# Four changes of order in a fused recurrent-attention, expert and gated-matrix kernel: row numbers, routing groups, state update and TensorE's tile order

### What does this kernel compute?

```python
# attention: B, H, S, D = 4, 8, 768, 48
for t in range(S):
    state = f[:, :, t, :, None] * state + np.einsum('bhd,bhe->bhde', k[:, :, t], v[:, :, t])
    y[:, :, t] = np.einsum('bhd,bhde->bhe', q[:, :, t], state)
...
# x = y as (3072 tokens, 384); experts: E = 8, F = 1024
noisy_logits = x @ w_gate + np.log1p(np.exp(x @ w_noise)) * noise
top2 = np.argpartition(-noisy_logits, 2, axis=1)[:, :2]
...
    h = np.maximum(x[mask] @ w1[e], 0.0)
    out[mask] += top2_w[mask, k, None] * (h @ w2[e])
...
# last stage, d_ff = 2048
h = x @ w_in
g = h - np.tanh(h)
return (g @ w_out).astype(np.float32)
```

### Which lines change?

The first two groups become 8 and 6 tiles. On VectorE, `new_state` now goes ahead of `route_places`; in tile 19, `route_rows` of group 1 goes ahead of the scalings of the last pair's keys and queries, and the queries are scaled in tile 20. On TensorE, state products follow the scores at once, and the transposed output and the logits of the tile before go ahead of the key-value products, which in the tile after a ranking also wait until the places have been read from the shared bank. On ScalarE, `keep_x` goes ahead of `shrinkage`, and `route_log` goes behind `keep_yT` where its group's last logits are made in that same tile.

```diff
--- before.py
+++ after.py
@@ -39,7 +39,7 @@
 UT = 2
 NU = NT // UT
 F_RING, QK_RING, V_RING = 3, 4, 3
-GROUPS = (7, 7, 4, 6)
+GROUPS = (8, 6, 4, 6)
 MOST = max(GROUPS)
 GROUP_AT = [sum(GROUPS[:i]) for i in range(len(GROUPS) + 1)]
 LAST = len(GROUPS) - 1
@@ -50,6 +50,7 @@
 RANKS_AT = {12: (0,), 18: (1,), 22: (2,)}
 ROWS_AT = {13: (0,), 19: (1,), 22: (2,)}
 MIX_AT = 23
+HELD_AT = 19
 FLAG_AT = 22
 FIRST_W_HIGH = {18: 0, 20: 1}
 FIRST_W_LOW = {21: (0,), 23: (1, 2)}
@@ -680,17 +681,21 @@
                     decay_log(w + 2)
                 if i + 1 < NT and keyed(i + 1):
                     key_rows(i + 1)
+                if i >= 1:
+                    keep_x(i - 1)
                 if odd and w + 2 < NU:
                     shrinkage(w + 2)
                 elif not odd and w + 3 < NU:
                     decay_exp(w + 3)
-                if i >= 1:
-                    keep_x(i - 1)
                 for q in FIRST_AT.get(i, ()):
-                    route_log(q, q)
+                    if GROUP_AT[q + 1] < i:
+                        route_log(q, q)
                 for q in RANKS_AT.get(i, ()):
                     route_exp(q, q)
                 keep_yT(i)
+                for q in FIRST_AT.get(i, ()):
+                    if GROUP_AT[q + 1] == i:
+                        route_log(q, q)
                 if i in FIRST_W_HIGH:
                     first_w_high(FIRST_W_HIGH[i])
 
@@ -1035,11 +1040,16 @@
 
             def attention(i):
                 scores(i)
+                if i % CHUNKS:
+                    from_state(i)
                 if i + 1 < NT and keyed(i + 1):
                     transpose_keys(i + 1)
-                if i % CHUNKS:
-                    from_state(i)
+                if i >= 1:
+                    transpose_y(i - 1)
+                    gates(i - 1)
                 if keyed(i):
+                    for q in RANKS_AT.get(i - 1, ()):
+                        pe.wait_ge(route_step, steps_before(q) + KEPT_STEPS)
                     done = key_values(i)
                     for q in RANKS_AT.get(i, ()):
                         done = ranks(q, q)
@@ -1048,9 +1058,6 @@
                         done = mm(pKV[:, R_FLAG:R_FLAG + 1], cst[:, C_ONES:C_ONES + P], beyond[:, :],
                                   start=True, stop=True)
                     done.then_inc(kv_ps, 1)
-                if i >= 1:
-                    transpose_y(i - 1)
-                    gates(i - 1)
                 within(i)
 
             def ranks(q, n, ps=pKV):
@@ -1170,6 +1177,7 @@
             for j in range(ROWS_WITHIN, M_TILES[0]):
                 m_rows(0, j)
             pe.wait_ge(state_ready, keyed_before(NT))
+            pe.wait_ge(route_step, steps_before(LAST - 1) + KEPT_STEPS)
             m_up_chunk(0)
             pe.wait_ge(g_ready, NT)
             m_up_chunk(1)
@@ -1346,25 +1354,31 @@
                 if i == 0:
                     scale_keys(1)
                     scale_queries(1)
-                if odd and w + 2 < NU:
+                if odd and w + 2 < NU and i != HELD_AT:
                     scale_keys(w + 2)
                 elif not odd and w + 2 < NU:
                     sum_up(w + 2)
                 if keyed(i):
-                    for q in RANKS_AT.get(i, ()):
-                        dve.wait_ge(kv_ps, keyed_before(i) + 1)
-                        route_places(q, q)
                     if i == FLAG_AT:
                         dve.wait_ge(kv_ps, keyed_before(i) + 1)
                         vec.tensor_copy(flag[:, :], pKV[:, R_FLAG:R_FLAG + 1]).then_inc(flag_ready, 1)
                         vec.tensor_copy(flag32[:, :], pKV[:, R_FLAG:R_FLAG + 1])
                     new_state(i)
-                if odd and w + 2 < NU:
+                    for q in RANKS_AT.get(i, ()):
+                        route_places(q, q)
+                if i == HELD_AT:
+                    for q in ROWS_AT[i]:
+                        route_rows(q, q)
+                    scale_keys(w + 2)
+                elif odd and w + 2 < NU:
                     scale_queries(w + 2)
+                elif i == HELD_AT + 1:
+                    scale_queries(w + 1)
                 if i >= 1:
                     keep_scores(i - 1)
                 for q in ROWS_AT.get(i, ()):
-                    route_rows(q, q)
+                    if i != HELD_AT:
+                        route_rows(q, q)
                 for q in FIRST_AT.get(i, ()):
                     route_first(q, q)
                 for q in FIRST_REST_AT.get(i, ()):
```

### Where does the old version spend its time?

The page is one execution under the profiler, slowest core; times in us unless marked ns, Lnnn a source line. Parts: engine busy times, 40 slices in busy tenths (PEclk is TensorE's granted clock), DMA queues, the critical chain, the costliest instruction groups (busy, mean ns, idle before and its releaser), DMA issues.

```text
span 1025.9 us, 15218 instructions
## 1 busy us (share of the span) xinstructions
PE 994.0 (97%) x6386; PEld 886.1 (86%) x6386; DVE 437.7 (43%) x854; ACT 339.7 (33%) x618; POOL 254.7 (25%) x158
## 2 busy tenths in 40 slices
PE   4999979999999999999999999999999999999998
PEld 3887859989999999999999998888888888888887
DVE  6899967222222223222222226534444344343332
ACT  6676624121221222222221225333333333333322
POOL 1003474202660705234060722201102011010000
PEclk9999989999999999999999999999999999999999
DMA  9998445431341333315041242101101011010000
GB/s 350 397 419 343 148 168 210 159 129 49 132 170 50 112 112 109 115 51 172 7 168 51 92 136 73 55 1 62 31 31 48 14 56 38 10 52 1 31 1 31
DMA packets 33483, 112.52 MB, mean 110 GB/s; under 512 B 4352, under 2 KB 17792, under 8 KB 28672
## 3 DMA queue, kind: packets, MB, share of 16 engines
q0 software_dynamic: 10032, 60.56, 16.5%
q1 hardware_dynamic: 23376, 50.91, 13.8%
HBM read 76.85 MB, written 34.60 MB: 109 GB/s over the span
## 4 chain that ended last, share of the span: by engine, by line
PE 90%; DVE 4%; issue 2%; POOL 1%; DMA 1%; ACT 1%; SPq 0%; DVEq 0%; ACTq 0%
PE bank L1092 22%; PE bank L1117 19%; PE bank L1142 19%; PE bank L1154 19%; PE bank L1074 2%; POOL expert_rows L539 1%; PE bank L981 1%; PE bank L1032 1%; PE bank L1113 1%; PE bank L1112 1%; PE bank L990 1%; DVE ft L1298 1%; PE bank L1019 1%; PE bank L1010 1%; DVE am L1342 1%
## 5 line engine op out<-in xcount | busy, mean ns | idle before, releaser
L1092 PE MATMUL bank<-dxs,slots 128*128 128x448 f32 (+1 forms) x1152 | 245.2, 357 | 3.4 <-issue 1.2
L1092 PEld LDWEIGHTS bank<-dxs,slots 128*128 128x128 f32 x1152 | 206.9, 189 | 13.3 <-issue 1.6
L1142 PE MATMUL bank<-dxs,slots 128*128 128x512 f32 x864 | 213.4, 392 | 0.2 <-DVE dxs L1778 0.2
L1563 DVE SCALAR_TENSOR_TENSOR g_lo<-bank,g_hi 128x384 fp32r<-128x384 f32 x128 | 71.3, 557 | 326.5 <-ACT g_hi L747 326.3
L1117 PE MATMUL bank<-slots,g_hi 128*128 128x384 f32 x768 | 196.1, 336 | 0.0
L1154 PE MATMUL bank<-g_hi,slots 128*128 128x512 f32 x576 | 192.7, 389 | 0.0
L1142 PEld LDWEIGHTS bank<-dxs,slots 128*128 128x128 f32 x864 | 160.6, 188 | 33.1 <-issue 0.6
L747 ACT ACTIVATE g_hi<-bank 128x384 fp32r<-128x384 f32 (+1 forms) x128 | 66.3, 518 | 355.7 <-PE bank L1113 189.2
L1117 PEld LDWEIGHTS bank<-slots,g_hi 128*128 128x128 f32 x768 | 139.6, 188 | 2.2
L1117 PE MATMUL bank<-slots,g_lo 128*128 128x384 f32 x384 | 129.0, 336 | 0.0
L1154 PEld LDWEIGHTS bank<-g_hi,slots 128*128 128x128 f32 x576 | 108.1, 188 | 22.4
(11 more groups left out here) (135 smaller groups left out, 891.6 us busy)
## 6 DMA issues: line engine op xcount, KB each, us to landing
raw_w<-w_all POOLq DMA_DIRECT2D x20, 1536.0 KB, 6.7
qk<-qk_t SPq DMA_DIRECT2D x11, 1024.0 KB, 9.6
expert_rows<-raw_w POOLq DMA_DIRECT2D x6, 1536.0 KB, 11.3
xg<-expert_rows SPq DMA_DIRECT2D x16, 576.0 KB, 4.2
expert_outs<-d_out SPq DMA_DIRECT2D x48, 192.0 KB, 2.0
vt<-v_pad SPq DMA_DIRECT2D x12, 512.0 KB, 13.8
ft<-f_t SPq DMA_DIRECT2D x11, 512.0 KB, 8.2
out<-d_out SPq DMA_DIRECT2D x18, 256.0 KB, 2.1
```

The lines of the kernel that those rows point to most:

```text
L1092: done = mm(pDH[s % 2][:, 0:n], slots[:, at:at + P], x_part[:, i % 2, k, 0:n], start=q == 0 and k == 0, stop=q == 2 and k == DK - 1)
L1142: done = mm(pDH[s % 2][:, :], slots[:, at:at + P], x_part[:, b % 2, k, :], start=n == 0 and k == 0, stop=n == 2 and k == DK - 1)
L1563: done = vec.scalar_tensor_tensor(g_lo[:, s % 2, 0:whole], pDH[s % 2][:, 0:whole], 0.0, g_hi[:, s % 2, 0:whole].bitcast(F32), ALU.max, ALU ...
```

### How long did it take before?

| | |
|---|---|
| time, median of 3 | 1028.57 us (1027.59 to 1029.11) |
| time of the profiled execution | 1027.64 us |
| its span, first to last instruction | 1025.9 us |
| mean granted TensorE clock | 0.991 |
| busy: TensorE / its weight loads | 994.0 us (97%) / 886.1 us (86%) |
| busy: VectorE / ScalarE / GpSimd | 437.7 (43%) / 339.7 (33%) / 254.7 us (25%) |
| TensorE's share of the chain that ended last | 90% |

### What was expected?

TensorE was taken as the bound, idle 7.2 us before the first expert rows and then almost always busy. A 4.7 us shorter chain plus 1 us of clock, attention at nothing, gave 5.7 us: 1022.8 us, between 1019.5 and 1026.0.

### Faster or slower?

Change in run time: +0.19%.

The changed kernel takes 1029.97 us (median of 17), the kernel before 1028.26 us (median of 17): a ratio of 1.0019, with a 95% interval of 1.0012 to 1.0026, so about 1.7 us slower. The prediction was 1022.8 us. The profiled execution took 1029.67 us, with a span of 1028.0 us.

What follows compares the result with a forecast made beforehand.

Steps and rivals of the forecast that it cites:

- The stop that was named: TensorE, done with the 24 tiles, stands idle 7.2 us until the first expert rows land.
- the chain of group 1's scatters: On GpSimd, up to the first expert rows: shortened by 4.7 us together, which fits into TensorE's idle 7.2 us.
- The earlier place of the row numbers: VectorE, tile 19: row numbers no longer behind two scalings and a wait; about 2 us of 3.3 us counted.
- Two fewer scatters: GpSimd, group 1: 12 scatters instead of 14 at 1.34 us each, saving 2.7 us.
- what starts it sooner should come off the end: TensorE after the first expert rows: almost always busy, so an earlier start should shorten the whole; 4.7 us counted.
- Inside attention ... I set these to nothing, give or take 2 us: VectorE and TensorE nearly balanced: earlier state and output copy give time, group 0's later logarithm costs; net nothing, within 2 us.
- The prediction's risk sentence: VectorE's backlog makes tile 19 come 7 us late, using up the gain: about 1031 us; chance of slower 0.05.
- The gain that was predicted for a shorter stop in clock (1 us): TensorE's first 27 matmuls: a shorter stop costs less clock; 1 us counted of 1.8 us.

### Why was the prediction wrong?

The main cause of the measured outcome: two things together. Starting the matrix work earlier runs into a second stop of 2.4 to 2.8 us, behind the load of the second expert's weights, and TensorE's new tile order makes attention longer (2.85 us in all). With TensorE's order put back and ScalarE's weight copies moved out of the way, the rest of the change takes 1024.29 us against 1028.24 for the kernel before; either remedy alone gives 1028.10 (the order) and 1028.02 us (the copies). The changed kernel takes 1029.97 us.

- *The stop that was named is real, and the earlier rows do shorten it.* The prediction had 4.7 us off the chain of group 1's scatters, which ends TensorE's 7.2 us of idle time behind attention. With TensorE's order put back, the rows land 3.75 us sooner than before. The earlier place of the row numbers gives 2.1 us of this, the size that was counted: the first scatter comes 3.3 us sooner after the start of tile 19 (6.6 us against 9.9), and tile 19 comes 1.25 us later. In the changed kernel, where VectorE's state update waits 0.95 us for the later key-value products, it comes 2.1 us sooner after that start (7.8 us), as reasoned, but the tile comes 1.8 us later. Two fewer scatters give 1.2 us instead of 2.7: twelve of them take 16.3 us from the first start to the last, not 11 steps of 1.34, as three of them now take 1.55 to 1.90 us beside VectorE.
- *The step that failed: "what starts it sooner should come off the end", because TensorE is almost always busy from there on.* Its busy share said that it did not wait before, not that it could run any sooner. With the order put back the first products started 3.7 us sooner, and 20 us later nothing of it was left: TensorE waited 2.8 us for the low half of the second hidden chunk (128 hidden values, of which ScalarE makes a high and VectorE a low half) and then ran nine products in 3.25 us, against 1.86 before. ScalarE takes its instructions in order, and the copy of the second expert's weights stands ahead of that chunk. The weights are asked for only behind the scatters of group 2. With group 1 out of the way 3.7 us earlier, group 2's scatters began 3.25 us sooner, and would have begun 0.4 us sooner still had they not waited for their row numbers. But its eight scatters took 12.8 us instead of 10.3, with three of them, not one, now beside VectorE's subtractions (read from the trace, not tested by an edit), so the request moved only from 154.20 to 153.45 us. The wait of 1.0 us at this place in the trace of before was the sign: two chains ended there within about a microsecond of each other, and the prediction followed one.
- *That this stop took the gain* is shown by taking it away. With the four weight copies two chunks later, the kernel with the order put back fell from 1028.10 to 1024.29 us, and the changed kernel from 1029.97 to 1028.02. The same edit in the kernel before gave 1028.90 us against 1028.24, no gain in the time. In the profiled executions it shortens the stretch from the first 27 products of the expert stage to the next branch in TensorE's program by 3.6, 3.5 and 0.9 us in these three: it pays where the start is early. Asking for half of the weights sooner moved the stop two chunks on, to the other half (1.9 us), and gave 1028.84 us.
- *"Inside attention ... I set these to nothing, give or take 2 us" was mis-sized.* It came to 1.85 us at tile 18, which used up all but 0.3 us of those 2.1 us, and to 2.85 us at the end of attention. It also made the row numbers of group 2 late. The prediction's risk sentence named the first group's later logarithm and the later key-value products. Neither is the main part: with groups of 7 and 7 again attention was just as long (last masked products at 144.57 us, changed kernel 143.98), and with the key-value products early again, too (144.60). The state products directly behind the scores are: with them put back as well, the last masked products begin at 141.63 us, 3.0 us sooner. In tile 1 they wait 1.90 us for a state that is not ready, with transposed keys that could have run meanwhile behind them, and from tile 10 on they cost 1.3 us. Part of tile 1 is clock: the granted clock was 0.50, the lower of its two levels, from 22 to 25 us, where the kernel before had 1.00. It was low ahead of the wait already (16 score products in 1.88 us, 1.16 in tile 2), the 16 state products behind the wait took 1.97 us (1.09 in tile 2), and it was 1.00 again from 28 us on, in work without a stop. The Trainium skill's page "TensorE: Matmul & The Clock Gate", section "What's actually happening", says that the engine falls to the lower of two clocks when idle and rises again when busy; these rows agree with it.
- *The gain that was predicted for a shorter stop in clock (1 us)* did not come: the first 27 products took 7.60 us in the changed kernel and 6.53 before. The first wait was shorter, 3.0 against 7.2 us, but the granted clock was 0.50 from 152 to 156 us in both. Single executions do not carry this term: over all nine kernels the 27 products took 6.30 to 7.76 us, behind waits of 2.1 to 7.3 us and in no order with them.

In-order issue on ScalarE is also what the Trainium skill's page "TensorE: Matmul & The Clock Gate" states in "Architectural detail" (ScalarE and VectorE as strict first-in-first-out queues). The trace agrees: with the order put back and the copies out of the way the second chunk's high half began 5.4 us after the first products (149.81 to 155.21), and with them in the way 10.8 us after (151.20 to 162.01).

What stays open: why the changed kernel with the copies moved gained 2 us in the median and not the expected 2.5 to 4, though its profiled execution had the 3.5 us up to the branch (the branch then took 3.2 us, 1.1 to 1.7 in the kernels with the copies in their old place or the order put back, and 2.3 in the kernel before with the copies moved); and which of the row order, the places behind the state and the groups carries how much of the 4 us that the rest gives.

### What carries over to other kernels?

When a transfer that ends an idle stretch is brought forward, look in the trace of before for what else ends within a few microseconds behind it on every in-order queue, as a short wait there (1.0 us here) becomes the next wall. Work that waits for a late load must not stand in a queue ahead of work that feeds the bottleneck: moving four copies two steps later gave nothing in the time by itself, and 2.0 and 3.8 us where the start was early. Look also at what the work that is moved forward will run beside: here scatters that began 3.25 us sooner ended 0.75 us sooner. In a pipelined tile loop, keep an independent piece of work between a product and the carried state that it needs.

### What did the runs show of the hardware?

A scatter's time on GpSimd is longer where VectorE subtracts two large operands in on-chip memory. Timeline of the changed kernel, both engines:

```profile
143.84 3.42 DVE L1399 TENSOR_TENSOR slots<-raw_w,slots 128x1536 fp32r<-128x1536 f32 x2
144.28 2.15 POOL L540 DMA_INDIRECT expert_rows<-x_all,row_b  x1 [0.30 <-issue]
146.74 1.37 POOL L540 DMA_INDIRECT expert_rows<-x_all,row_a  x1 [0.30 <-issue]
...
152.73 1.75 DVE L1399 TENSOR_TENSOR slots<-raw_w,slots 128x1536 fp32r<-128x1536 f32 x1
153.51 1.81 POOL L540 DMA_INDIRECT expert_rows<-x_all,row_b  x1 [0.30 <-issue]
```

A scatter alone takes 0.97 us. The one issued at 153.51 ends at 155.32, which is 0.84 us after the subtraction's end at 154.48; the other two also end 0.84 and 0.85 us after one of the subtractions (at 145.59 and 147.26). In the kernel before, one of the eight scatters of group 2 ran beside such a subtraction (1.37 us), and the eight took 10.3 us; in the changed kernel three did, and they took 12.3 us (12.8 us with TensorE's order put back). That the subtractions are the cause is read from these ends; no run changed them alone. The Trainium skill's page "SBUF — State Buffer", section "SBUF: two separate sides", describes a port pair shared by VectorE and GpSimd as an exclusive lock that one holds for a whole instruction, and names VectorE operations with two operands in that memory among the holders, though only against a GpSimd operation that reads it. The ends behind the subtractions fit such a lock; whether a scatter is such an operation no run here shows.
